# Logits in four column strips, and stage D dealt out one step earlier

## The chip, the cores and the metric

The kernel runs on 1 core of one Trainium2 chip. The metric is device time in microseconds of one execution; the value given for a kernel is the median of several runs.

## The reference

```python
X = np.fft.rfft(x, axis=1)                       # x: 8 x 2496 x 256
y = np.fft.irfft(X * (filt_r + 1j * filt_i)[None], n=2496, axis=1)
x = y.reshape(19968, 256)
# first mixture: 8 experts, 256 -> 1024 -> 256, one expert for a token
logits = x @ w_gate                              # 256 x 8
e = argmax(logits); gate = softmax(logits)[e]
x = gate * (relu(x @ w1[e]) @ w2[e])
# second mixture: the same with a skip: only where x @ w_skip > 0, and added to x
```

All is fp32. What matters for this change is the filter along the sequence and the 8 logits of each of the 19,968 filtered rows; the choice of an expert, the gate and the place of a row in its expert's region come from them.

## The kernel before

Instructions are written out for each engine by hand, with semaphores between them. Every engine works in program order, so a wait holds up everything behind it on that engine. `filter_stage` does the filter and the routing of the first mixture (the first 700 us or so); two `mixture_stage` follow, which nothing here changes.

**The filter** is a Fourier transform of length 2496 = 52 x 48, in four stages of fp32 matmuls per batch (8 batches). Stage A (`stage_a`, L849) is 12 matmuls of 104x104 by 512 columns, written to DRAM (`a_dram`) to be rearranged. Stages B (L863) and C (L877) have 13 steps each: B makes a pair of frequency blocks in `p_b`, VectorE multiplies them by the filter (`filter_b`, L716 to L725), C transforms back into `p_c`, ScalarE copies to `c_out` (`copy_c`, L633) and issues its store to `c_dram`. Stage D (`stage_d`, L887) is 12 matmuls of 104x104 by 512 columns from `c_in`, each giving two groups of 104 rows of the filtered x in `p_d`.

**What follows a D.** VectorE copies `p_d` to `rows` (`copy_d`, L733). TensorE transposes the two groups, in four pieces, to `p_t` (`transpose_d`, L899), ScalarE copies those to one of two buffers `row_t` (`copy_t`, L642), and `logits` (L915) multiplies: for each group and half of the 256 columns, the stationary operand is a 128x104 piece of `row_t` and the moving one is the 8 columns of `wg`. The result lies in `p_l` as 104 rows x 24 groups x 8.

**The order.** B and C of batch b and D of batch b-1 share a stretch, `stage_bcd(b, d, ...)`, in steps i = 0 to 15. Step i has on TensorE, in this order: B i (to 12), D i-2 (steps 2 to 13), transposes of D i-3, logits of D i-4, C i-1. VectorE has filter i, then copy_d i-2. ScalarE has copy_t i-3, then copy_c i-1. After the stretch come the 12 matmuls of A for batch b+2, with `ranks` (two small matmuls) after the seventh. The last batch's D runs alone behind the others, with `look_ahead` and `turn_ahead` (products of the second gate with w2 for the mixture) between its steps; its routing is in two halves of 12 groups.

**Routing.** When a batch's logits are complete, VectorE takes the maximum, the one-hot choice and the gate (`shift_logits`, `choose_expert`, `weigh_rows`), TensorE the ranks, VectorE the places (`sum_groups`, `place_rows`, `take_places`); GpSimd then scatters the 24 groups of `rows` by indirect DMA (L584) into the region of the first mixture. `rows` is one buffer: `copy_d` of the next batch waits, at every second step, for four groups of that scatter to have landed. Only the last batch has a buffer of its own, `end_rows`.

`look_ahead` (L960) already uses the array in column strips: a stationary operand of 32 columns writes to 32 of the 128 partitions of `p_b`, four such operands side by side.

**SyncE's queue** has, in this stretch: wait for the stores of A, load b_in 0; c_in 3 and 4, each behind a count of D matmuls; b_in 1; c_in 5; b_in 2 and 3, each behind a count of B steps. Stores of A and the loads of c_in 0 to 2 follow in A's stretch.

Of the kernel before, what the change touches and what calls it, by code (L numbers as in the profile page):

```python
# [323 lines left out]
def filter_stage(nc, keep, k, x_t, fr_t, fi_t, w_gate, c_ma, c_mb, c_mc, c_md, c_sign, c_ident, c_before,  # L324
# [12 lines left out]
    ROUNDS, H = sum_rounds(G), G // 2  # L337

# [3 lines left out]
    with ExitStack() as ctx:  # L342
# [15 lines left out]
        wg = sb("wg", [128, 2, E])  # L358
# [12 lines left out]
        row_t = sb("row_t", [128, 2, 4 * PA])  # L371
# [29 lines left out]
        p_l = ps("p_l", [PA, 512])[:, 0:G * E].rearrange("p (g e) -> p g e", e=E)  # L401

        p_l_end = p_c[1][:, 0:G * E].rearrange("p (g e) -> p g e", e=E)
# [18 lines left out]
        t_done, t_copied, logits_done = sem("t_done"), sem("t_copied"), sem("logits_done")  # L422
        shifted_ready, exp_done, chosen = sem("shifted_ready"), sem("exp_done"), sem("chosen")
# [9 lines left out]
        def sync(sp):  # L433
# [108 lines left out]
            sp.dma_start(wg[:], w_gate.rearrange("(c p) e -> p c e", c=2)).then_inc(consts_in, 16)  # L542
            sp.wait_ge(set_up, 5)
# [25 lines left out]
        def gpsimd(pool):  # L569
            nc.gpsimd.memset(k["ones"][:], 1.0).then_inc(set_up, 1)  # L570
            nc.gpsimd.memset(k["zero_rows"][:], 0.0).then_inc(set_up, 1)
            nc.gpsimd.memset(rows[:, :, D:], 0.0).then_inc(set_up, 1)
            pool.wait_ge(set_up, 3)

            nc.gpsimd.memset(k["zero_rows"][:, TOKEN:TOKEN + 1], BIG).then_inc(set_up, 1)
            nc.gpsimd.memset(wg2[:], 0.0).then_inc(set_up, 1)

            def scatter(t, source, places, lo=0, hi=G):
                pool.wait_ge(placed, t + 1)
                pool.sem_inc(passed, 1)  # L580
# [8 lines left out]
            pool.wait_ge(set_up, 5)  # L589
# [12 lines left out]
            for t, lo, hi in HALVES:  # L602
                scatter(t, end_rows, end_idx, lo, hi)
            for i in range(NC):
                pool.wait_ge(scattered[i], 16 * 4 * B)
            pool.wait_ge(zeros_stored, 16 * 2 * NB)
            pool.sem_inc(k["ready"][0], 1)

        def scalar(act):
# [81 lines left out]
            for gp in range(GP):  # L691
                copy_t(B - 1, gp)
                if gp == 6:
                    copy_ahead(1)
                    keep_ahead(1)
                if gp == 9:
                    exp(*HALVES[0])
            exp(*HALVES[1])
# [7 lines left out]
        def vector(dve):  # L706
# [29 lines left out]
            def beside_bcd(b, d):  # L736

                for i in range(UP + 1):
                    if i < UP:
                        filter_b(b, i)  # L740
                    if d is not None and 0 <= i - 2 < GP:
                        copy_d(d, i - 2)
# [10 lines left out]
            def shift_logits(t, lo=0, hi=G):  # L753
                link = Chain(dve, gate_step, CHAIN_A * t, t + 1)

                dve.wait_ge(logits_done, GP * (B - 1) + hi // 2 if hi - lo < G else GP * t + GP)
# [48 lines left out]
            dve.wait_ge(set_up, 5)  # L805
# [4 lines left out]
            dve.wait_ge(set_up, 9)  # L810
# [7 lines left out]
            dve.wait_ge(set_up, 10)  # L818
# [9 lines left out]
            for t, lo, hi in HALVES:  # L828
                if lo > 0:
                    shift_logits(t, lo, hi)  # L830
                    choose_expert(t, lo, hi)
                    weigh_rows(t, lo, hi)
                sum_groups(t, lo, hi)
                place_rows(t, lo, hi)
                take_places(t, lo, hi)
# [3 lines left out]
        def tensor(pe):  # L839
# [63 lines left out]
            def logits(b, gp):  # L903

                last = isinstance(b, int) and b == B - 1
                pe.wait_ge(t_copied, GP * b + gp + 1)
                if gp == 0 and past(b, 1):
                    pe.wait_ge(chosen, b)
                if last and 2 * gp == H:
                    pe.wait_ge(c_copied, UP * B)  # L910
                to = p_l_end if last and 2 * gp >= H else p_l
                for i in range(2):
                    for c in range(2):
                        at = (2 * i + c) * PA
                        mm = nc.tensor.matmul(to[:, 2 * gp + i], row_t[:, gp % 2, at:at + PA], wg[:, c],  # L915
                                              start=(c == 0), stop=(c == 1))
                mm.then_inc(logits_done, 1)
# [61 lines left out]
            pe.wait_ge(set_up, 5)  # L979
# [16 lines left out]
            for gp in range(GP + 2):  # L996
# [4 lines left out]
                if gp >= 2:  # L1001
                    logits(B - 1, gp - 2)
# [4 lines left out]
                if gp == 11:  # L1007
                    ranks(*HALVES[0])
            look_ahead(2)
# [699 lines left out]
```

## Time and profile before

| what | time |
|---|---|
| median of 3 runs | 2221.87 us (2212.61 to 2240.35) |
| the profiled execution | 2224.03 us, span 2222.3 us |
| TensorE matmul busy | 2015.5 us (91% of the span) |
| VectorE busy | 1197.8 us (54%) |
| ScalarE busy | 619.2 us (28%) |
| GpSimd busy | 622.3 us (28%) |
| `p_l` L915 on the chain that ended last | 3% of the span |
| `p_d` L887 | 5% |
| `p_c` L877 | 5% |
| `p_b` L863 | 4% |

Busy shares are means over stages with different limits. The chain that ended last is followed back from the last instruction, at each point to what released it, or to the instruction before it on its engine. An fp32 matmul is recorded as two, a transpose as one. The granted clock is given as a share of 2.4 GHz.

### The profile page before, as it was taken

Reading aid. Unit: us, or ns where it says so; the run is one execution under the profiler, and the core shown is the slowest. Engines: PE = TensorE matmul, PEld = TensorE weight load, DVE = VectorE, ACT = ScalarE, POOL = GpSimd, SP = SyncE. Lnnn points to the kernel's source line nnn. Section 1 sums busy time; section 2 is a strip of 40 time slices with the busy share of each in tenths; the row PEclk is TensorE's granted clock in tenths of the full one; section 3 lists DMA queues with packets and bytes.
Section 4 is the critical chain, followed back from the end, with each engine's and each line's share of the span. In section 5 each row is a group of like instructions: output and inputs, shape, how many; then the busy total and the mean of one; then the engine's idle time right before and its main releaser. Section 6 shows DMA issues by size and latency. Waiting matters only on the chain.

```text
span 2222.3 us, 43710 instructions
## 1 busy us (share of the span) xinstructions
PE 2015.5 (91%) x12465; PEld 1615.0 (73%) x12466; DVE 1197.8 (54%) x3121; ACT 619.2 (28%) x1078; POOL 622.3 (28%) x634
## 2 busy tenths in 40 slices
PE   5879999999983999999899999999998499999996
PEld 2344554455542998999799998999897488889985
DVE  2245656556644556565655656565655455554543
ACT  1312322332211223222323222222322233332422
POOL 1102244323444133233233224223233122121212
PEclk7778989998976999999999999999999699999998
DMA  8866678667552122121212212121112223332311
GB/s 242 261 193 198 187 210 251 209 184 228 146 190 85 49 69 69 52 75 46 79 48 72 68 63 66 57 75 45 60 33 93 67 87 100 93 113 75 98 30 49
DMA packets 160816, 245.13 MB, mean 110 GB/s; under 512 B 21499, under 2 KB 122096, under 8 KB 160767
## 3 DMA queue, kind: packets, MB, share of 16 engines
q1 hardware_dynamic: 105163, 157.90, 23.9%
q0 software_dynamic: 29760, 50.81, 7.0%
q10 hardware_dynamic: 25844, 35.79, 5.3%
q8 instruction: 28, 0.46, 0.1%
q14 instruction: 21, 0.17, 0.0%
HBM read 144.25 MB, written 126.64 MB: 122 GB/s over the span
## 4 chain that ended last, share of the span: by engine, by line
PE 83%; DMA 6%; DVE 4%; issue 4%; POOL 1%; ACT 1%; DVEq 1%; POOLq 0%; SPq 0%; ACTq 0%
PE mix_p_o L1582 30%; PE mix_p_h L1564 15%; PE mix_p_t L1564 14%; PE p_c L877 5%; PE p_d L887 5%; PE p_b L863 4%; PE mix_p_t L1553 3%; PE p_l L915 3%; PE p_c L849 2%; DMA a_dram<-a_out 2%; PE p_t L899 1%; DMA region<-rows,idx 1%; DMA c_dram<-c_out 1%; POOL region L584 1%; DVE scan L230 1%
## 5 line engine op out<-in xcount | busy, mean ns | idle before, releaser
L1582 PE MATMUL mix_p_o<-mix_w_hi,mix_h_hi 128*128 128x266 f32 (+1 forms) x1855 | 534.9, 288 | 17.6 <-DVE mix_rows L1514 7.8
L1582 PE MATMUL mix_p_o<-mix_w_hi,mix_h_lo 128*128 128x266 f32 (+1 forms) x1832 | 521.0, 284 | 0.0
L1582 PE MATMUL mix_p_o<-mix_w_lo,mix_h_hi 128*128 128x266 f32 (+1 forms) x1832 | 520.5, 284 | 0.0
L1319 POOL DMA_INDIRECT out<-mix_rows,mix_out_idx x252 | 250.1, 993 | 441.6 <-DVE mix_rows L1516 344.7
L1582 PEld LDWEIGHTS mix_p_o<-mix_w_hi,mix_h_hi 128*128 128x128 f32 x1855 | 349.7, 189 | 23.1 <-DVE mix_rows L1514 8.4
L1315 POOL DMA_INDIRECT region<-mix_rows,mix_next_idx x168 | 164.0, 976 | 654.6 <-DVE mix_rows L1514 610.0
L1582 PEld LDWEIGHTS mix_p_o<-mix_w_hi,mix_h_lo 128*128 128x128 f32 x1832 | 344.5, 188 | 2.5
L1582 PEld LDWEIGHTS mix_p_o<-mix_w_lo,mix_h_hi 128*128 128x128 f32 x1832 | 345.7, 189 | 0.0
L1375 ACT ACTIVATE mix_h_hi<-mix_p_h 128x512 fp32r<-128x512 f32 x252 | 150.5, 598 | 578.5 <-PE mix_p_h L1564 576.8
L584 POOL DMA_INDIRECT region<-rows,idx x168 | 172.3, 1025 | 404.5 <-issue 404.5
L1476 DVE SCALAR_TENSOR_TENSOR mix_h_lo<-mix_p_h,mix_h_hi 128x512 fp32r<-128x512 f32 x252 | 173.2, 690 | 81.3 <-ACT mix_h_hi L1375 74.2
L1476 DVE SCALAR_TENSOR_TENSOR mix_h_lo<-mix_p_t,mix_h_hi 128x512 fp32r<-128x512 f32 x252 | 170.1, 689 | 79.9 <-ACT mix_h_hi L1375 75.4
L1564 PE MATMUL mix_p_h<-mix_x_hi,mix_w_hi 128*128 128x512 f32 (+1 forms) x504 | 199.0, 395 | 13.9 <-DVE mix_x_lo L1413 9.5
L1564 PE MATMUL mix_p_h<-mix_x_hi,mix_w_lo 128*128 128x512 f32 (+1 forms) x504 | 198.0, 393 | 0.0
L1564 PE MATMUL mix_p_h<-mix_x_lo,mix_w_hi 128*128 128x512 f32 (+1 forms) x504 | 197.1, 391 | 0.0
L1375 ACT ACTIVATE mix_h_hi<-mix_p_t 128x512 fp32r<-128x512 f32 x252 | 150.8, 598 | 161.7 <-PE mix_p_t L1564 158.4
L1564 PE MATMUL mix_p_t<-mix_x_hi,mix_w_hi 128*128 128x512 f32 (+1 forms) x504 | 190.4, 378 | 3.0 <-DVE mix_h_lo L1476 3.0
L1564 PE MATMUL mix_p_t<-mix_x_hi,mix_w_lo 128*128 128x512 f32 (+1 forms) x504 | 192.6, 382 | 0.0
L1564 PE MATMUL mix_p_t<-mix_x_lo,mix_w_hi 128*128 128x512 f32 (+1 forms) x504 | 191.0, 379 | 0.0
L1514 DVE TENSOR_SCALAR mix_rows<-mix_p_o,mix_kept 128x266 f32 (+1 forms) x168 | 82.7, 494 | 192.6 <-PE mix_p_o L1582 183.1
L716 DVE TENSOR_TENSOR scaled<-p_b,filters 128x512 f32<-128x512 f32 x104 | 71.8, 691 | 200.5 <-PE p_b L863 197.9
L877 PE MATMUL p_c<-filtered,mc 64*96 64x256 f32 x832 | 130.6, 437 | 23.0 <-DVE filtered L725 16.3
(200 smaller groups left out, 2732.7 us busy)
## 6 DMA issues: line engine op xcount, KB each, us to landing
mix_xin<-region SPq DMA_DIRECT2D x65, 520.0 KB, 3.7
stage<-w SPq DMA_DIRECT2D x32, 1024.0 KB, 5.2
a_dram<-a_out SPq DMA_DIRECT2D x48, 416.0 KB
c_dram<-c_out ACTq DMA_DIRECT2D x104, 192.0 KB
c_in<-c_dram SPq DMA_DIRECT2D x48, 416.0 KB
stage<-x_t ACTq DMA_DIRECT2D x36, 416.0 KB
b_in<-a_dram SPq DMA_DIRECT2D x16, 768.0 KB, 5.8
region<-zero_rows SPq DMA_DIRECT2D x16, 520.0 KB, 3.5
```

The lines of the kernel that those rows point to most:

```text
L584: pool.indirect_dma_start(out=region[0], out_offset=bass.IndirectOffsetOnAxis(ap=places[:, g:g + 1], axis=0), in_=source[:, g], in_offset= ...
L716: nc.vector.tensor_tensor(scaled[:, up % 2, 0], parts, fr[:, 0:2] if up == 0 else both(fr[:, up + 1:up + 2]), ALU.mult)
L863: mm = nc.tensor.matmul(p_b[up % 2][i * HALF:(i + 1) * HALF, c * D:(c + 1) * D], mb[:, 2 * up + i, c], b_in[:, 2 * up + i], start=True, st ...
L877: mm = nc.tensor.matmul(p_cc[0:PB, i, 0:D], mc[at, up, c], filtered[at, up % 2, c], start=(c == 0), stop=(c == 1))
L887: nc.tensor.matmul(p_d[:], md[:], c_in[:, gp // 2 % NS_D, 2 * D * (gp % 2):2 * D * (gp % 2) + 2 * D], start=True, stop=True).then_inc(d_do ...
L1315: pool.indirect_dma_start(out=region[1], out_offset=bass.IndirectOffsetOnAxis(ap=next_idx[:, par, n:n + 1], axis=0), in_=rows[:, par, n, Y ...
L1319: pool.indirect_dma_start(out=out, out_offset=bass.IndirectOffsetOnAxis(ap=out_idx[:, par, n:n + 1], axis=0), in_=rows[:, par, n, Y:Y + D] ...
L1375: nc.scalar.activation(h_hi[:, f], p_h[f % 4], ACT.Relu).then_inc(h_hi_done, 1)
L1476: nc.vector.scalar_tensor_tensor(out=h_lo[:, f], in0=p_h[f % 4], scalar=0.0, in1=h_hi[:, f].bitcast(F32), op0=ALU.max, op1=ALU.subtract).t ...
L1514: ins = nc.vector.tensor_scalar(to, p_o[n % 2][:, 0:DX], gate, None, ALU.mult)
L1564: mm = nc.tensor.matmul(p_h[f % 4][:, 0:width], w[:, at], x[:, c, 0:width], start=(c == 0 and i == 0), stop=(c == 1 and i == 2))
L1582: mm = nc.tensor.matmul(p_o[n % 2][:, 0:DX], h[:, f, tok], w[:, f], start=(f == 0 and i == 0), stop=(f == chunks - 1 and i == len(products ...
```

## The change

**Logits.** `wg` is padded with zeros to 32 columns. Two D steps are taken together (q = 0 to 5, four groups of rows). `flat_logits` makes the padded `wg` the stationary operand (128x32) and a piece of `row_t` (104 columns) the moving one; the four groups go to four strips of 32 partitions of `p_flat`, with two products each for the halves of the 256 columns. ScalarE copies the 128x104 result to `flat` (`copy_flat`), and `logits` turns it back by one product: `flat` stationary (128x104), moving `strip`, the 32 columns of the identity that hold the 8 live rows of each strip. It lands in `p_l` as before. `row_t` has four buffers. `p_flat` is the last 104 columns of the bank of `p_l` (or of `p_c` for the last 12 groups of the last batch).

**D.** The stretch has steps 0 to 14. D is dealt out over steps 1 to 12, transposes over 2 to 13, flat_logits over the even steps 4 to 14, logits over the odd ones 5 to 13 with the last behind the loop. VectorE's copy_d and ScalarE's copy_t move with them.

**The last batch.** Same pairs; on VectorE the first half's choice, gate, sums and places stand one after another in the D steps 8 to 11, where before the sums and places came after the last copy_d; on TensorE its ranks come at step 10 instead of 11.

```diff
-        wg = sb("wg", [128, 2, E])
+        wg = sb("wg", [128, 2, SPAN])
-        row_t = sb("row_t", [128, 2, 4 * PA])
+        row_t = sb("row_t", [128, 4, 4 * PA])
+        flat = [sb(f"flat{i}", [128, PA]) for i in range(2)]
+        strip = k["ident"][:].rearrange("p (j l) -> p j l", j=PER)[:, :, 0:E]
...
-            sp.wait_ge(set_up, 5)
+            sp.wait_ge(set_up, 6)
+            sp.dma_start(wg[:, :, 0:E], w_gate.rearrange("(c p) e -> p c e", c=2)).then_inc(consts_in, 16)
+            nc.gpsimd.memset(wg[:], 0.0).then_inc(set_up, 1)
...
             def copy_t(b, gp):
                 act.wait_ge(t_done, GP * b + gp + 1)
-                if past(b, 1) or gp >= 2:
-                    act.wait_ge(logits_done, GP * b + gp - 1)
-                nc.scalar.activation(row_t[:, gp % 2], p_t[:, 0:4 * PA], ACT.Copy).then_inc(t_copied, 1)
+                if past(b, 1) or gp >= 4:
+                    act.wait_ge(flat_done, PAIRS * b + gp // 2 - 1)
+                nc.scalar.activation(row_t[:, gp % 4], p_t[:, 0:4 * PA], ACT.Copy).then_inc(t_copied, 1)
+            def copy_flat(b, q):
+                act.wait_ge(flat_done, PAIRS * b + q + 1)
+                if past(b, 1) or q >= 2:
+                    act.wait_ge(logits_done, PAIRS * b + q - 1)
+                nc.scalar.activation(flat[q % 2][:], p_flat[at_end(b, q)], ACT.Copy).then_inc(flat_copied, 1)
             def beside_bcd(b, d):                                  # ScalarE
-                for i in range(1, UP + 3):
-                    if d is not None and 0 <= i - 3 < GP:
-                        copy_t(d, i - 3)
+                for i in range(1, UP + 2):
+                    if d is not None and 0 <= i - 2 < GP:
+                        copy_t(d, i - 2)
+                    if d is not None and i >= 4 and i % 2 == 0:
+                        copy_flat(d, (i - 4) // 2)
...
             def beside_bcd(b, d):                                  # VectorE
-                    if d is not None and 0 <= i - 2 < GP:
-                        copy_d(d, i - 2)
+                    if d is not None and 0 <= i - 1 < GP:
+                        copy_d(d, i - 1)
...
+            def flat_logits(b, q):
+                pe.wait_ge(t_copied, GP * b + 2 * q + 2)
+                if q == 0 and past(b, 1):
+                    pe.wait_ge(chosen, b)
+                for c in range(2):
+                    for j in range(PER):
+                        at = (2 * (j % 2) + c) * PA
+                        mm = nc.tensor.matmul(p_flat[at_end(b, q)][j * SPAN:(j + 1) * SPAN], wg[:, c],
+                                              row_t[:, (2 * q + j // 2) % 4, at:at + PA], start=(c == 0), stop=(c == 1))
+                mm.then_inc(flat_done, 1)
+            def logits(b, q):
+                pe.wait_ge(flat_copied, PAIRS * b + q + 1)
+                to = p_l_end if at_end(b, q) else p_l
+                nc.tensor.matmul(to[:, 4 * q:4 * q + 4], flat[q % 2][:], strip,
+                                 start=True, stop=True).then_inc(logits_done, 1)
             def stage_bcd(b, d, banks_copied):
-                for i in range(UP + 3):
+                for i in range(UP + 2):
...
+                    if d is not None and 0 <= i - 1 < GP:
+                        stage_d(d, i - 1)
                     if d is not None and 0 <= i - 2 < GP:
-                        stage_d(d, i - 2)
-                    if d is not None and 0 <= i - 3 < GP:
-                        transpose_d(d, i - 3)
-                    if d is not None and 0 <= i - 4 < GP:
-                        logits(d, i - 4)
+                        transpose_d(d, i - 2)
+                    if d is not None and i >= 4 and i % 2 == 0:
+                        flat_logits(d, (i - 4) // 2)
+                    if d is not None and i >= 5 and i % 2 == 1:
+                        logits(d, (i - 5) // 2)
                     if 1 <= i <= UP:
                         stage_c(b, i - 1, banks_copied)
+                if d is not None:
+                    logits(d, PAIRS - 1)
...
             for gp in range(GP):                                   # VectorE, last batch
                 copy_d(B - 1, gp)
                 if gp == 8:
                     shift_logits(*HALVES[0])
+                    choose_expert(*HALVES[0])
                 if gp == 9:
-                    choose_expert(*HALVES[0])
+                    weigh_rows(*HALVES[0])
                 if gp == 10:
-                    weigh_rows(*HALVES[0])
+                    sum_groups(*HALVES[0])
+                if gp == 11:
+                    place_rows(*HALVES[0])
+                    take_places(*HALVES[0])
+            route(*HALVES[1])
```

## Rows read from the trace of the kernel before

**Rows 1.** The chain of waits in a middle step: start us, us, what.
```profile
371.30 1.04 PE p_d L887 x2
372.33 0.36 PE p_t L899 x4
372.69 0.65 PE p_l L915 x8
373.34 1.04 PE p_c L877 x8
374.38 1.01 PE p_b L863 x8
```

**Rows 2.** The chain of waits at the end of a batch.
```profile
401.01 1.06 PE p_c L877 x8
402.17 0.60 ACT c_out L633
402.92 0.32 ACTq L636
403.41 0.53 ACT row_t L642
403.98 0.90 PE p_l L915 x8
404.88 7.95 PE p_c L849 x14
```

**Rows 3.** The chain of waits at the start of D in one batch.
```profile
352.69 6.12 DMA region<-rows,idx
358.84 0.70 DVE rows L733
359.59 1.10 PE p_d L887 x2
```

**Rows 4.** The chain of waits: first and last of six stretches from landing to logits' end.
```profile
212.90 0.70 DVE rows L733
...
260.52 3.69 PE p_c L849 x8
...
565.99 0.70 DVE rows L733
...
611.87 0.37 DVE mx L196
```

**Rows 5.** The timeline of TensorE, strips of look_ahead: start us, us, instructions.
```profile
611.69 0.62 PE L960 MATMUL p_b<-stage,wg 128*32 128x512 f32 x2
611.70 0.62 PE L960 MATMUL p_b<-a_out,wg 128*32 128x512 f32 x2
612.14 0.60 PE L960 MATMUL p_b<-stage,wg 128*32 128x512 f32 x2
```

**Rows 6.** Instructions by line on ScalarE: busy us, mean ns, idle before.
```profile
L642 ACT ACTIVATE row_t<-p_t 128x416 f32<-128x416 f32 x96 | 49.7, 517 | 181.9 <-PE p_t L899 178.1 <-PE p_l L915 1.9 <-ACT c_out L633 1.8
L671 ACT ACTIVATE ahead<-p_c 128x160 f32<-128x160 f32 x4 | 1.2, 304 | 4.2 <-PE p_c L970 4.2
```

**Rows 7.** Busy time by stretch: PE, PEld, DVE, ACT, POOL; then the granted clock.
```profile
215.00:218.00 3.00, 3.00 (x14) 1.51 (x14) 1.18 (x3) 1.11 (x2) 2.15 (x3) 0.50 0.68 222
277.00:290.00 13.00, 13.00 (x46) 5.56 (x44) 6.47 (x13) 1.70 (x3) 10.03 (x10) 0.50 0.89 334
352.00:358.00 6.00, 6.00 (x22) 2.28 (x20) 2.25 (x5) 0.76 (x2) 4.65 (x5) 0.50 0.91 346
622.00:650.00 28.00, 24.08 (x88) 14.85 (x92) 4.15 (x6) 3.10 (x6) 21.39 (x22) 0.50 0.67 199
```

**Rows 8.** The timeline of TensorE at the first batch with D.
```profile
130.60 2.03 PE L877 MATMUL p_c<-filtered,mc 64*96 64x256 f32 x8 [0.55 <-DVE filtered L725]
```

**Rows 9.** The chain of waits in the last batch.
```profile
639.02 8.58 DMA b_in<-w_t
...
697.68 2.68 DMA region<-filters,end_idx
```

More of the change, by code:

```diff
@@ L337, in filter_stage, with at_end @@
     ROUNDS, H = sum_rounds(G), G // 2
+    PAIRS = GP // 2
+    def at_end(b, q):
+        return int(isinstance(b, int) and b == B - 1 and 4 * q >= H)
     HALVES = ((B - 1, 0, H), (B, H, G))
@@ L399, in p_a @@
             return p_c[gp % 2]
-        p_l = ps("p_l", [PA, 512])[:, 0:G * E].rearrange("p (g e) -> p g e", e=E)
-        p_l_end = p_c[1][:, 0:G * E].rearrange("p (g e) -> p g e", e=E)
+        p_ll = [ps("p_l", [128, 512])[:], p_cc[:, 1]]
+        p_l, p_l_end = (x[0:PA, 0:G * E].rearrange("p (g e) -> p g e", e=E) for x in p_ll)
+        p_flat = [x[:, 512 - PA:] for x in p_ll]
         p_p = ps("p_p", [128, 512])[:, 0:2 * G * E].rearrange("p (a g e) -> p a g e", a=2, e=E)
@@ L422, in filter_stage @@
         t_done, t_copied, logits_done = sem("t_done"), sem("t_copied"), sem("logits_done")
+        flat_done, flat_copied = sem("flat_done"), sem("flat_copied")
         shifted_ready, exp_done, chosen = sem("shifted_ready"), sem("exp_done"), sem("chosen")
@@ L541, in sync @@
             sp.dma_start(tok[:], c_tok).then_inc(consts_in, 16)
-            sp.dma_start(wg[:], w_gate.rearrange("(c p) e -> p c e", c=2)).then_inc(consts_in, 16)
-            sp.wait_ge(set_up, 5)
+            sp.wait_ge(set_up, 6)
+            sp.dma_start(wg[:, :, 0:E], w_gate.rearrange("(c p) e -> p c e", c=2)).then_inc(consts_in, 16)
             sp.dma_start(wg2[:, :, 0:E], w_gate2.rearrange("(c p) e -> p c e", c=2)).then_inc(wg2_in, 16)
@@ L587, in scatter @@
                     ).then_inc(scattered[g // 4], 16)
-            pool.wait_ge(set_up, 5)
+            pool.wait_ge(set_up, 6)
             pool.wait_ge(sign_in, 16)
@@ L692, in scalar @@
                 copy_t(B - 1, gp)
+                if gp >= 2 and gp % 2 == 0:
+                    copy_flat(B - 1, (gp - 2) // 2)
                 if gp == 6:
@@ L697, in scalar @@
                     exp(*HALVES[0])
+            copy_flat(B - 1, PAIRS - 1)
             exp(*HALVES[1])
@@ L736, in beside_bcd @@
             def beside_bcd(b, d):
-                for i in range(UP + 1):
-                    if i < UP:
-                        filter_b(b, i)
-                    if d is not None and 0 <= i - 2 < GP:
-                        copy_d(d, i - 2)
+                for i in range(UP):
+                    filter_b(b, i)
+                    if d is not None and 0 <= i - 1 < GP:
+                        copy_d(d, i - 1)
             def logits_of(lo):
@@ L754, in shift_logits @@
                 link = Chain(dve, gate_step, CHAIN_A * t, t + 1)
-                dve.wait_ge(logits_done, GP * (B - 1) + hi // 2 if hi - lo < G else GP * t + GP)
+                dve.wait_ge(logits_done, PAIRS * (B - 1) + hi // 4 if hi - lo < G else PAIRS * t + PAIRS)
                 shift(link, nc.vector, logits_of(lo)[:, lo:hi], mx[:, lo:hi], shifted[:, lo:hi], PA, hi - lo, shifted_ready)
@@ L804, in vector @@
             dve.wait_ge(consts_in, 16 * 6)
-            dve.wait_ge(set_up, 5)
+            dve.wait_ge(set_up, 6)
             for m in range(2):
@@ L809, in vector @@
             nc.vector.tensor_copy(k["ones_r"][:], k["ones"][:]).then_inc(set_up, 1)
-            dve.wait_ge(set_up, 9)
+            dve.wait_ge(set_up, 10)
             beside_bcd(1, 0)
@@ L817, in vector @@
             nc.vector.memset(end_rows[:, :, D:], 0.0).then_inc(set_up, 1)
-            dve.wait_ge(set_up, 10)
+            dve.wait_ge(set_up, 11)
             route(B - 2)
@@ L823, in vector @@
                     shift_logits(*HALVES[0])
+                    choose_expert(*HALVES[0])
                 if gp == 9:
-                    choose_expert(*HALVES[0])
+                    weigh_rows(*HALVES[0])
                 if gp == 10:
-                    weigh_rows(*HALVES[0])
[L828 to L835, printed above, removed]
+                    sum_groups(*HALVES[0])
[3 more added lines that the diff above has]
+            route(*HALVES[1])
             make_table(dve, nc, k, 0, table_buf, p_table, table_step, tiles_known, table_turned)
@@ L901, in transpose_d @@
                 mm.then_inc(t_done, 1)
[L903 to L907, printed above, removed]
+            def flat_logits(b, q):
+                pe.wait_ge(t_copied, GP * b + 2 * q + 2)
+                if q == 0 and past(b, 1):
                     pe.wait_ge(chosen, b)
-                if last and 2 * gp == H:
+                if at_end(b, q) and 4 * q == H:
                     pe.wait_ge(c_copied, UP * B)
[L911 to L917, printed above, removed]
+                for c in range(2):
[9 more added lines that the diff above has]
+                                 start=True, stop=True).then_inc(logits_done, 1)
             def stage_bcd(b, d, banks_copied):
-                for i in range(UP + 3):
+                for i in range(UP + 2):
                     if d is None and i == A_AT:
@@ L978, in tensor @@
             pe.wait_ge(consts_in, 16 * 6)
-            pe.wait_ge(set_up, 5)
+            pe.wait_ge(set_up, 6)
             stage_bcd(1, 0, 3 * GP)
@@ L1000, in tensor @@
                     transpose_d(B - 1, gp - 1)
-                if gp >= 2:
-                    logits(B - 1, gp - 2)
+                if gp >= 3 and gp % 2 == 1:
+                    flat_logits(B - 1, (gp - 3) // 2)
+                if gp >= 4 and gp % 2 == 0:
+                    logits(B - 1, (gp - 4) // 2)
                 if gp == 6:
@@ L1006, in tensor @@
                     turn_ahead(1)
-                if gp == 11:
+                if gp == 10:
                     ranks(*HALVES[0])
+            logits(B - 1, PAIRS - 1)
             look_ahead(2)
```

## The prediction

> **What bounds the kernel now.** I read the chain of waits first. In the middle of the spectral stage a step of B, C and D is one unbroken run of TensorE work [rows 1]: D 1.04 us, transposes 0.36, logits 0.65, C 1.04, B 1.01, 4.10 us together, and the next step begins where this one ends. No other engine is on the chain there, so what TensorE is spared in a step is spared in full. The logits take 8 recorded matmuls a step, two to each of four fp32 products, for only 8 columns each; they pay for loading 104 columns of weights. The chain leaves TensorE at two places. At a batch's end [rows 2] the last C ends at 402.07; ScalarE copies c_out, issues its store, copies the last row_t, and only then do the last logits run, to 404.88. At the start [rows 3] VectorE's first copy into `rows` waits for the scatter of the batch before (it lands at 358.81), and the second D (359.59) waits for that copy. VectorE and TensorE both work in program order, so all that is written behind these two stands still as well.
>
> Six batches start D behind such a landing. From the first copy into `rows` to the end of the last logits they take 279.8 us: the first 212.90 to 260.52, 47.6 us, the last 565.99 to 611.87, 45.9 [rows 4], the one of rows 2 and 3 46.0. The rest between batches (seven matmuls of A, ranks, placement on VectorE, scatter) isn't touched.
>
> **Part 1, logits by fours.** Two steps' logits, 2 x 0.65 = 1.31 us, become one `flat_logits` (8 products, 16 recorded matmuls of 104 columns, weights of 32 columns, four column strips) and one `logits` (one product, 2 records). The nearest rows for strips are those of look_ahead [rows 5]: strips start in twos 0.01 us apart and all four come round again after 0.45 us, about the 0.43 that 2 x 512 columns take at 2.4 GHz: four run at once and their weight loads cost nothing visible. At 104 columns that is 16/4 x 2 x 104/2.4 GHz = 0.35 us. The upper end is that strips gain nothing: 16 records at the spacing of the old logits, 0.65/8 = 0.082, are 1.31. I take 0.6, nearer to look_ahead, which is the same shape but for the moving width, and keep 0.25 for the start of a new shape and for loads that a short stream may not cover. The last product: 2 records of 104 weight columns at 0.082 to 0.1 are 0.2. A pair thus costs 0.8 (ends 0.55 and 1.5) for 1.31: **-0.51**. Five pairs of a batch lie in the run of full steps: -2.55.
>
> The Trainium skill (TensorEngine Tiling, Key Properties) has the array drain when the tiling mode changes, and this change adds one more mode to every second step; by look_ahead's rows that is less than the 0.25 allowed above. The same skill (TensorE: Matmul & The Clock Gate, Part 3) says that weight loads overlap running matmuls only where row groups differ, and column strips share theirs; look_ahead at 512 columns shows no such cost, and by the rule a flat would be 16 loads of 2 x 32 columns, some 0.4 us, dearer.
>
> ScalarE gains six copies of 104 columns a batch: 0.30 us as the nearest copy (160 columns), less than the 0.52 of row_t's 416 [rows 6], so I take 0.27. ScalarE has a gap in each step, and nothing waits closely for it, except at the end. `row_t` now has four buffers, so copy_t waits for nothing new. The extra memset on GpSimd and SyncE's wait for it before the w_gate load are single instructions long before the first logits, behind constants that load anyway: nothing (if late, a microsecond).
>
> **Part 2, the batch's end.** The last step has C, then flat_logits, a copy, the last product. From C's end: c_out's copy and store as now (ScalarE free 1.34 us after C's end, where copy_t starts at 403.41), copy_flat 0.27, its semaphores 0.1, last product 0.2: 1.95. Before it was 404.88 - 402.07 = 2.8, of which the last transposes (0.36) now stand ahead of C. **-0.5** a batch. New stall: the last product waits for copy_flat, and A's first matmul and the softmax wait behind it. The 1.34 of ScalarE alone are the lower bound, and the upper is no gain at all.
>
> **Part 3, D one step earlier.** Everything of D moves: matmul, copy, transposes, SyncE's later c_in loads (each waits for a D two or four matmuls back, which moves with it) and their queue neighbours, the b_in loads, which still wait for a B. c_in's first loads land during A, well before. For the six batches behind a scatter the landing does not move, since nothing ahead of it does. The first D runs free in the gap ahead of C 0; but the second D, blocked until the landing, now stands behind B 2 instead of B 3, and on VectorE filter 2 now stands behind the blocked copy. So at the landing one B (1.01) and one C (1.04) that were hidden in the wait are still to do: **+2.05** a batch. This cancels what dealing D out earlier seems to bring: one step fewer in all, but the step saved was one without a wait. In sum per batch at full clock: -2.55 - 0.5 + 2.05 = -1.0, 45.0 us from landing to end.
>
> **Part 4, the clock.** Before the landing TensorE now has nothing from the end of B 2 on, some 6 us. In the profile it was then working at half clock: 6.00 us busy of 6.00 at a granted 0.50 from 352 to 358 (1.2 GHz), and back at 2.4 when the second D started [rows 7]: it paid for its slowness inside the wait. Idle instead, it will start D at 1.2 GHz. What a low spell costs is half of its length. Lengths seen: 3 us (215 to 218), 6 (352 to 358), 13 (277 to 290, TensorE fully busy throughout), and all of 622 to 650 in the last batch [rows 7]. I take 6.8 us, **+3.4**, for five of the six, and 2.4 for the last, whose work ahead of the landing runs closest to it. Bounds: 0 (clock kept) and 6.5 (13 us). Six batches: 6 x 45.0 + 19.4 = 289.4 against 279.8, **+9.6** (some of the old ones had already paid for half clock, which is in the 279.8).
>
> **Part 5, the first and the last batch.** Batch 0 has no scatter to wait for and C 0 comes only 0.55 us after B [rows 8]: at most that half a microsecond of D 0 is free; pairs -2.55, the end -0.5 twice over as it ran at half clock there: **-4**. In the last batch D runs alone at half clock, where a pair saves 1.0: two pairs' worth of logits lie ahead of D 5, whose end frees the c_in buffer and so SyncE's w_t loads, 8.58 us to landing, for which look_ahead(1) waits [rows 9]. All that is 2 us earlier. Behind it the first half's placement moves into the loop, ranks one step earlier; but weigh_rows now waits for the exponential ahead of copy_d(10), and each copy_d ahead of the scans waits for a D, so of that only 0.3 remains. From there 24 scatters follow one another on GpSimd, the last at 697.68 [rows 9], and the mixture starts behind them. Together **-2.3**.
>
> **Sum.** +9.6 - 4 - 2.3 = +3.3 on the profiled 2224.03. Around the span of 2222.3 lie 1.7 us that stay. The median of the three runs is 2.2 lower, so 2225 by that; of this I take off one for bcd ends that feed A a little sooner after dense work, and say **2224 us**: no change.
>
> **Rivals.** *The clock holds*, or returns at once. D 0 now runs in the gap that first lets it fall. For it: D 0 now runs in the gap between B 1 and C 0, so the engine is busier just ahead of the wait; against: the spells of rows 7, one of which lasted through 28 us of work. Then six batches cost 270 instead of 279.8: -9.8 - 4 - 2.3 = -16, **2206**. Chance 0.18.
> *The strips don't overlap at 104 columns* (slower): the place is flat_logits, priced at 1.31 with the last product 0.2, so a pair 1.5 instead of 0.8. 7 x 6 + 3 = 45 pairs on the path. It decides from 1.1 us a pair on, where the batch at full clock gains nothing (1.31 - 0.2). At a middling 1.3, +0.5 each: +22, **2246**. For it: each record has its own load, and a stream of 87 ns hides less than one of 427. Against: rows 5. The Trainium skill's rule of row groups, named in part 1, would lead here. Chance 0.18.
> *Long spells*: 10 us instead of 6.8 adds 1.6 x 6, **2234**. For it 277 to 290. Chance 0.10.
> That D isn't really dealt out earlier can't be: the loops' bounds all move together. It can be earlier without effect, which is part 3. The forecast itself, 2216 to 2232, has 0.48; the rest, 0.06, is the spread between executions (2212.61 to 2240.35 before).
>
> **Range and chances.** 2204 to 2244 takes in half-overlapping strips and the held clock, leaving out the worst of the strips. 2%, about what a measurement of this kernel can tell from no change, is 44 us: neither the best nor the usual worst case gets there. Faster 0.01, same 0.96, slower 0.03.
>
> **What would show it.** Right: in a middle step pair, flat at 0.5 to 0.7 us and last product 0.2; the second D still directly behind the copy that ends the wait, with B 3 and C 1 after it; TensorE idle for some 6 us ahead and at 1.2 GHz for 5 to 9 after; 48 to 49 us from landing to the last product, 1.9 from last C to it; look_ahead(1) 2 us earlier against its batch's start. Wrong: D's matmuls at 0.5 us each right after the wait (then 2206); records of flat 0.08 apart (then 2246); or the landing itself coming earlier or later, which I hold fixed.

## The result: 14 us faster, and the profile after

The changed kernel takes 2207.38 us (median of 13 runs, 2202.49 to 2211.63), the one before 2221.25 (13 runs, 2212.61 to 2240.35). The ratio is 0.9937, with a 95% interval of 0.9921 to 0.9952. I had forecast no change, 2224 us; the time lies in the range, but the kernel gained 14 us where the sum said that it would lose 2.

The profiled execution took 2202.5 us, with a span of 2200.7. That is 4.9 below the median, and the profile of before was 2.8 above its own: of the 21.5 us between the two profiles, 7.7 are scatter, which the ledger below has to find.

**A middle pair of steps.** The chain of waits (start us, us, what):

```profile
364.53 1.01 PE p_b L880 x8
365.55 1.04 PE p_d L904 x2
366.58 0.36 PE p_t L916 x4
366.94 0.49 PE p_l L930 x16
367.44 1.04 PE p_c L894 x8
368.47 1.01 PE p_b L880 x8
369.49 1.04 PE p_d L904 x2
370.52 0.36 PE p_t L916 x4
370.88 0.12 PE p_l L938 x2
```

B, C, D and the transposes are to the hundredth those of [rows 1]. The flat product is 16 records in 0.49 us, 0.03 each, and the last product 0.12: 0.61 for a pair, where two steps' logits were 1.31. The pair is 0.69 shorter and still one unbroken run of TensorE work.

**The end of a batch.** The chain of waits:

```profile
384.27 1.12 PE p_c L894 x8
...
385.49 0.60 ACT c_out L643
...
386.24 0.32 ACTq L646
...
386.73 0.27 ACT flat L658
...
387.04 0.37 PE p_l L938 x2
```

From the last C's end (385.39) to the last product's (387.41) it is 2.0 us; it was 2.8 [rows 2]. The flat product itself runs beside ScalarE and isn't on the chain.

**The start of D behind a scatter.** The timeline of TensorE (start us, us, instructions, idle before and its releaser):

```profile
403.32 1.11 PE L894 MATMUL p_c<-filtered,mc 64*96 64x256 f32 x8 [1.34 <-DVE filtered L746]
404.36 1.08 PE L880 MATMUL p_b<-b_in,mb 96*64 96x256 f32 x8
412.65 2.04 PE L904 MATMUL p_d<-c_in,md 104*104 104x512 f32 x2 [7.20 <-DVE rows L754]
...
415.31 2.03 PE L894 MATMUL p_c<-filtered,mc 64*96 64x256 f32 x8
417.26 1.66 PE L880 MATMUL p_b<-b_in,mb 96*64 96x256 f32 x8
418.85 1.11 PE L904 MATMUL p_d<-c_in,md 104*104 104x512 f32 x2
```

This is the picture that the prediction drew. TensorE has nothing for 7.2 us, since the second D now stands ahead of B 3; it went idle at full clock (C in 1.11) and comes back at half (C in 2.03), until a B at 417.26 is under way (it takes 1.66, and 1.08 at full clock). The busy times by stretch say the same (PE, PEld, DVE, ACT, POOL, then the granted clock):

```profile
411.00:418.00 7.00, 5.35 (x18) 2.74 (x20) 3.34 (x6) 1.11 (x2) 5.48 (x6) 0.50 0.81 297
419.00:458.00 39.00, 38.55 (x330) 21.32 (x330) 26.46 (x50) 13.51 (x27) 10.50 (x11) 1.00 0.67 187
388.00:404.00 16.00, 14.66 (x52) 5.64 (x52) 10.87 (x34) 7.38 (x13) 2.18 (x2) 1.00 0.68 215
```

The third of them had no line in the prediction. It is A's stretch behind a batch's end, at full clock. In the kernel before, the same place ran at half at first. TensorE's timeline of before there:

```profile
404.74 8.09 PE L849 MATMUL p_c<-stage,ma 104*104 104x512 f32 x14
```

and of after, the same 14 records (from the start of the first to the start of the last it is 7.50 us before and 6.05 after):

```profile
387.33 6.64 PE L866 MATMUL p_c<-stage,ma 104*104 104x512 f32 x14
```

### Where the time went, from profile to profile

Stretches as in the prediction (from the first copy into `rows` to the end of the last logits; scatter: the first instruction of a batch's scatter on GpSimd), us:

| piece | before | after | difference | forecast |
|---|---|---|---|---|
| start of the kernel to batch 1's first B | 126.4 | 120.6 | -5.8 | 0 |
| from there to the end of batch 0's logits | 59.35 | 49.95 | -9.4 | -4 |
| the seven pieces between stretches (A, ranks, places, scatter, landing) | 155.8 | 150.0 | -5.8 | -1 |
| the six stretches of batches 1 to 6 | 279.7 | 281.0 | +1.3 | +9.6 |
| last batch, copy into its rows to its scatter | 46.4 | 43.8 | -2.6 | -2.3 |
| the rest | 1554.7 | 1555.5 | +0.8 | 0 |

The first row is most likely scatter between executions: all that the diff puts ahead of that point is a memset and a load of `wg`, which the slowest start, 128.7 us, has too. It was -4.4 before anything that the diff touches had run (the end of A for the first batch lies at 25.6 before and 21.2 after, behind the first stores to `a_dram`), and over the 12 profiles of this study batch 1's first B starts anywhere from 120.6 to 128.7. One thing keeps this from being settled: the five earliest starts, 120.6 to 124.6, are the five profiles of kernels with the strips and all of D early, and the other seven lie at 125.1 to 128.7. No run shows a reason for it. Without this row the profiles differ by 15.7, near the 13.9 of the medians. So three rows are to be explained: 5.4 us more from the first batch than forecast, 4.8 between the stretches, 8.3 in them.

### The profile page after: what moved, and what is told of

It reads as the page before. It is cut to its first block, busy times and chain, and to the rows that moved or that the text cites. A ratio compares the mean times of both kernels' runs of the same rounds, so it can differ in the third digit from the quotient of the medians.

```text
span 2200.7 us, 44036 instructions
## 1 busy us (share of the span) xinstructions
PE 1953.4 (89%) x12561; PEld 1556.8 (71%) x12562; DVE 1197.5 (54%) x3121; ACT 631.6 (29%) x1126; POOL 618.4 (28%) x635
## 4 chain that ended last, share of the span: by engine, by line
PE 81%; DMA 6%; issue 4%; DVE 4%; POOL 1%; ACT 1%; DVEq 0%; SPq 0%; POOLq 0%; ACTq 0%
PE mix_p_o L1611 30%; PE mix_p_h L1593 15%; PE mix_p_t L1593 15%; PE p_c L894 5%; PE p_d L904 5%; PE p_b L880 4%; PE mix_p_t L1582 3%; PE p_c L866 2%; DMA a_dram<-a_out 2%; PE p_t L916 1%; DMA region<-rows,idx 1%; DMA c_dram<-c_out 1%; PE p_l L930 1%; POOL region L594 1%; ACT c_out L643 0%
## 5 line engine op out<-in xcount | busy, mean ns | idle before, releaser
L1593 PE MATMUL mix_p_h<-mix_x_hi,mix_w_hi 128*128 128x512 f32 (+1 forms) x504 | 199.2, 395 | 14.3 <-DVE mix_x_lo L1442 9.6
L904 PE MATMUL p_d<-c_in,md 104*104 104x512 f32 x192 | 115.9, 688 | 51.3 <-DVE rows L754 34.4
```

The lines of the kernel that those rows point to most:

```text
L904: nc.tensor.matmul(p_d[:], md[:], c_in[:, gp // 2 % NS_D, 2 * D * (gp % 2):2 * D * (gp % 2) + 2 * D], start=True, stop=True).then_inc(d_do ...
L1593: mm = nc.tensor.matmul(p_h[f % 4][:, 0:width], w[:, at], x[:, c, 0:width], start=(c == 0 and i == 0), stop=(c == 1 and i == 2))
```

## The experiments

**Theory**: the parts are as the prediction had them. The strips gain, D's earlier place costs, because it takes a B and a C out of a wait and leaves TensorE to restart at half clock; only the sizes are off. **Rival 1**: dealing D out earlier is itself a gain, and the strips matter little. **Rival 2**: the gain lies in the first batch or in the last one's reorder. Ratios below are to the kernel before as it was timed beside each run (medians 2219.24, 2223.15 and 2218.84), with 95% intervals.

### The change once more

> The changed kernel once more, for a second profile on the chip of the kernels below. In the first profile the B of batch 1 started at 120.6 us, 5.8 us earlier than before the change, though nothing ahead of it is changed. Theory 1 (that start varies between executions, and the change is worth about 16 us): it moves by some us here, and what follows it stays: 44 us for the first D stretch, 47.5 for the next four, 6.05 for the seven matmuls of A. Rival (the early start belongs to the change): 120 to 121 again, and a time 20 us below before. Time by theory 1: 2203 to 2210.

2205.57 us, ratio 0.9925 (0.9896 to 0.9954). The stretches of b1 to b5 are 46.6 to 46.9, that of b6 44.31. The six-stretch pattern repeats.

### Each half of the change alone

`strips_late_d` is the changed kernel with D where it was before:

```diff
-                    if d is not None and 0 <= i - 1 < GP:
-                        stage_d(d, i - 1)
-                    if d is not None and 0 <= i - 2 < GP:
-                        transpose_d(d, i - 2)
...
+                    if d is not None and 0 <= i - lag < GP:
+                        stage_d(d, i - lag)
+                    if d is not None and 0 <= i - lag - 1 < GP:
+                        transpose_d(d, i - lag - 1)
...
```

(`lag` is 2; flat_logits, logits, copy_d, copy_t and copy_flat one step later with it; 16 steps.)

> Only the logits by strips, D at the steps 2 to 13 as before. Theory 1: each of the six stretches takes 46.0 - 5 x 0.69 + 0.3 (the last flat has no C to hide its copy) = 43 us against 46.0, nothing lost to the clock; with first and last batch some -22 us, 2197 to 2203: faster than the whole change (2207). Rival (early D carries the gain): -5 to -12, 2209 to 2216, slower than the whole change.

`early_d_only` is the kernel before, with its old logits, and D one step earlier:

```diff
-                        stage_d(d, i - 2)
+                        stage_d(d, i - 1)
...
-                        transpose_d(d, i - 3)
+                        transpose_d(d, i - 2)
...
-                        logits(d, i - 4)
+                        logits(d, i - 3)
```

> Only D one step earlier, the logits as before the change. Theory 1 (behind a scatter the early D is a loss: one B and one C come out of the wait, and TensorE restarts at half clock): each stretch from landing to last logits takes 47.6 + 5 x 0.69 = 51 us, against 46.0 before, so 5 x 5 = +25 us, less up to 10 at the first batch: 2232 to 2245, slower than before. Rival (the early D is what gained, by its first batch and by a clock held in A): 2205 to 2218, faster than before.

| kernel | median us | ratio | stretches of b1 to b6 |
|---|---|---|---|
| strips, D late | 2197.08 (6 runs) | 0.9893 (0.9858 to 0.9929) | 43.2, 43.4, 46.2, 44.6, 43.0, 46.2 |
| old logits, D early | 2231.01 (12) | 1.0052 (1.0026 to 1.0079) | 49.1, 49.7, 50.1, 50.2, 50.3, 47.3 |
| both | 2205.57 (7) | 0.9925 (0.9896 to 0.9954) | 46.6, 46.6, 46.9, 46.8, 46.7, 44.3 |

Rival 1 falls: D early alone makes the kernel slower (by 12 us), and the strips alone are worth 22 us. Beside the strips the cost of the early D is 8.5 us on the medians, with overlapping intervals, but the six stretches show it: 281.0 and 277.8 us in the two profiles of the change, 266.4 with D late. The two halves multiply to 0.9944, the whole change measured 0.9925, within both intervals. The timeline of the kernel with old logits and D early:

```profile
418.53 1.08 PE L862 MATMUL p_b<-b_in,mb 96*64 96x256 f32 x8
426.95 2.03 PE L886 MATMUL p_d<-c_in,md 104*104 104x512 f32 x2 [7.33 <-DVE rows L733]
...
429.61 2.03 PE L876 MATMUL p_c<-filtered,mc 64*96 64x256 f32 x8
431.56 1.86 PE L862 MATMUL p_b<-b_in,mb 96*64 96x256 f32 x8
433.36 1.10 PE L886 MATMUL p_d<-c_in,md 104*104 104x512 f32 x2
```

The wait and the half clock are there without any strip. With the strips and D late, the chain of waits at a batch's end shows a price that the whole change doesn't pay:

```profile
314.35 1.06 PE p_c L897 x8
...
315.51 0.60 ACT c_out L643
...
316.75 0.53 ACT row_t L652
...
317.32 0.61 PE p_l L933 x16
...
317.95 0.27 ACT flat L658
...
318.26 0.37 PE p_l L941 x2
```

Two copies of ScalarE and the flat product stand one behind the other after the last C: 3.2 us to 318.63, where the changed kernel has 2.0 and before had 2.8. So D's earlier step does bring 1.2 us at each end, and takes more at each start.

### D late for the first batch only

```diff
+                lag = 2 if isinstance(d, int) and d == 0 else 1
```

> The whole change, but batch 0's D at the steps 2 to 13; all other batches as in the change. Theory A (the early D 0 fills TensorE ahead of C 0 and so brings the full clock back at once, where before B, C and D ran at half clock until 140 us): the first stretch goes from 44.3 us back to 46 or 47 and its low-clock time from 0 to 3 us or more, time +5 to +8 against the whole change, 2212 to 2216. Theory B (it is only where the clock's changes happened to fall in that execution): within 2 us of the whole change.

2208.39 us (12 runs), 0.9943 (0.9923 to 0.9964), 2.8 above the change's 2205.57; the intervals overlap. In the profile (of the second-longest execution of the twelve, 2213.42 us) batch 0 took 55.2 us from batch 1's first B to its last logits, where the change has 50.0 and before 59.35. But `strips_late_d`, whose batch 0 is written the same, has 51.0 there, and `fill_wait` (below), whose batch 0 is that of the change, has 52.3. TensorE is at half clock at that point, and when it comes back differs between executions. That part of the 9.4 us comes from D 0's new place is likely; how much stays open.

### The last batch's reorder undone

VectorE's order and the ranks of the first half as before, the rest as changed:

```diff
                 if gp == 8:
                     shift_logits(*HALVES[0])
-                    choose_expert(*HALVES[0])
                 if gp == 9:
-                    weigh_rows(*HALVES[0])
+                    choose_expert(*HALVES[0])
...
```

> The whole change, but in the last batch VectorE's and TensorE's order of the first half's routing as before (choice, gate and ranks a step later, sums and places after the last copy). By the prediction's working the new order is worth 0.3 us and the strips the rest of the last batch's gain: the first scatter of the last batch comes within 1 us of the changed kernel, counted from the batch's first copy (43.8 us there). Rival (the reorder is the 2.7 us that the last batch gained): it comes 2 to 3 us later, 46 us or more.

2210.48 us (5 runs), 0.9948 (0.9928 to 0.9967), 0.9937 for the change. From the copy into the last batch's rows to its scatter it takes 43.4 us; the change has 43.8 and, in its second profile, 43.5, before has 46.4. The reorder is worth nothing that these show, and the 2.6 us are the strips', less what is scatter: `early_d_only`, whose last batch is written as before, has 45.5. Rival 2 falls for the last batch. For the first batch it stands in part: 9.4 us of the profile's gain lie there.

### Filling the wait

If the half clock behind the wait is its price, work in the wait must take it away. Matrix products whose results nobody reads stand ahead of the second D, for the batches 1 to 5:

```diff
+                    if d is not None and i == 2 and past(d, 1) and not (isinstance(d, int) and d == B - 2):
+                        for _ in range(17 if isinstance(d, int) and d == B - 3 else 28):
+                            nc.tensor.matmul(p_pp[0:PA, 384:512], md[:], k["ident"][0:PA, :], start=True, stop=True)
```

`fill_wait` has 18 of them (12 for batch 5), `fill_whole_wait` 28 (17).

> The whole change, with matmuls that nobody reads ahead of the second D: 18 of 104 weights by 128 columns (12 for batch 5), some 5 us of TensorE's wait for the scatter. Theory 1 (after that wait TensorE runs 5 to 7 us at half clock, which costs 2.5 to 3.5 us a batch): the stretches of batches 1 to 5 fall from 47 us to 44, low-clock time in them to 0; -15 us, 2188 to 2193. Rival (those stretches are long for another reason, or the filling runs past the landing): 46 us or more, 2203 to 2215.

2203.87 us (6 runs), 0.9905 (0.9883 to 0.9928). The dose was too small, since I had taken the products for longer than they are. The timeline of TensorE:

```profile
409.82 4.18 PE L951 MATMUL p_p<-ident,md 104*104 104x128 f32 x36
418.08 2.04 PE L905 MATMUL p_d<-c_in,md 104*104 104x512 f32 x2 [4.08 <-DVE rows L755]
```

One costs 0.23 us, together 4.2, and 4.1 us of idleness were left: D still restarts at half clock. This run alone decides nothing.

> The kernel with filling matmuls again, now 28 of them (17 for batch 5). The first filling was 18 at 0.23 us each, 4.2 us, and left 4.1 us of idle; the clock fell later than before, but it fell. 28 are 6.5 of the 7.2 to 8.2 us. Theory 1: no low-clock time in the stretches of batches 1 to 5, 44.0 to 44.5 us each instead of 47: -13 us against the whole change, 2189 to 2195. Rival (the level after a wait has another cause than the wait): 46 us or more again, 2200 to 2208.

2191.14 us (6 runs, 2184.6 to 2197.99), 0.9882 (0.9858 to 0.9906). The timeline:

```profile
396.21 1.08 PE L881 MATMUL p_b<-b_in,mb 96*64 96x256 f32 x8
397.23 6.36 PE L951 MATMUL p_p<-ident,md 104*104 104x128 f32 x56
404.86 1.11 PE L905 MATMUL p_d<-c_in,md 104*104 104x512 f32 x2 [1.27 <-DVE rows L755]
...
406.25 1.11 PE L895 MATMUL p_c<-filtered,mc 64*96 64x256 f32 x8
```

With 1.3 us of idleness D and everything behind it runs at full clock. All six stretches are 44.3 to 44.6, none with any time at half clock, where the change has 46.9 to 47.7 in five: 2.6 to 3.1 us each, 14.3 together (11.2 by its second profile). The medians say 14 to 16, the ratios 10 to 12. That shows the price of the clock by taking it away, and the length of a stretch without it: 44.4, where part 3 had 45.0.

### Only the first D early

Here I looked for the best of both: D 0 in the gap ahead of C 0, all else of D late (the edit against `strips_late_d`).

```diff
+                    if d is not None and i == 1:
+                        stage_d(d, 0)
-                    if d is not None and 0 <= i - lag < GP:
+                    if d is not None and 1 <= i - lag < GP:
```

> Strips, with only D 0 ahead of C 0; D 1 to 11 and VectorE's copies at the late steps. Theory 1 (the gain of an early D is the clock held by D 0 in the gap ahead of C 0, its loss the B and C pulled out of the wait; D 0 alone gives the first without the second): the four stretches of batches 1 to 5 at 43 us with no or little low clock, first C at full clock; 2190 to 2197, at or below the strips alone (2197). Rival (D 0 early does nothing where C 0 waits anyway): as strips alone, 2197 +- 2, with low-clock spells inside stretches as frequent.

2204.29 us (6 runs; the profiled one, 2212.29, is the slowest), 0.9910 (0.9890 to 0.9930). The second D is again behind B 3, but the stretches are 45.1 to 47.8, longer than with all of D late in four of six. The timeline:

```profile
341.91 1.08 PE L883 MATMUL p_b<-b_in,mb 96*64 96x256 f32 x8
347.99 2.04 PE L907 MATMUL p_d<-c_in,md 104*104 104x512 f32 x2 [5.00 <-DVE rows L755]
349.82 0.90 PE L919 MATMUL p_t<-ident,rows 104*128 104x104 f32 x4
350.65 2.03 PE L897 MATMUL p_c<-filtered,mc 64*96 64x256 f32 x8
```

Everything ahead of the wait now runs at full clock, and everything behind it at half, until a B at 352.60 is under way. With all of D late the order is the other way round in the batches 1 and 2 (batch 5 has no half clock, and 3, 4 and 6 pay behind the landing). That kernel's timeline at batch 2:

```profile
266.49 2.02 PE L897 MATMUL p_c<-filtered,mc 64*96 64x256 f32 x8 [2.38 <-ACT a_out L627]
268.44 1.97 PE L883 MATMUL p_b<-b_in,mb 96*64 96x256 f32 x8
...
276.17 1.12 PE L907 MATMUL p_d<-c_in,md 104*104 104x512 f32 x2
```

The engine had idled a little longer ahead of C 0 (2.38 us, where the kernel with D 0 early has 1.21), fell to half clock there, and had paid for most of it before the landing. My expectation was wrong because it took the half clock for a cost of the wait's length alone; filling the small gap moved the fall from a place where it is free to one where it isn't. The six stretches are 274.6 us here, with 37.1 us of half clock in them, and 266.4 with all of D late, with 18.2. In the ratios (0.9910 and 0.9893) the difference is 4 us, inside the intervals, so the loss is shown for the stretches and not for the whole.

### The last C behind the last transposes

The 3.2 us at the end of `strips_late_d` can be had without moving D: C 12 (and its copy) one step later, behind the transposes of D 11.

```diff
-                    if 1 <= i <= UP:
+                    last_c = UP if d is None else UP + 1
+                    if 1 <= i < UP:
                         stage_c(b, i - 1, banks_copied)
+                    if i == last_c:
+                        stage_c(b, UP - 1, banks_copied)
```

> The kernel with only D 0 early, and the last C one step later, behind the last transposes, so that it covers the copy that the last flat waits for. Theory 1: the end of a batch from 3.1 to about 2.0 us after the work ahead of it, and seven matmuls of A in 6.05 us everywhere instead of 7.5 in some batches: -1 to -2.5 us a batch against the kernel with only D 0 early, 2180 to 2190. Rival (the store of the last C, a microsecond later, delays the c_in loads and takes it back): within 2 us of the kernel with only D 0 early.

`d0_early_c_last`, the kernel above with this edit: 2201.33 us (6 runs), 0.9898 (0.9879 to 0.9917). The ends are as short as expected, but the time is not, as the stretches keep their half clock (272.4 us for the six, 36.3 of them at half).

> Strips with D at the old, late steps, and the last C one step later (without D 0 early, which moved the clock's fall out of the wait into the stretch). Theory 1: stretches of batches 1 to 5 at 42 us where the clock holds, A's seven matmuls in 6.05 us; the low spell starts ahead of C 0 and is over, or mostly, by the landing: 2188 to 2196, below strips alone (2197). Rival (without the late tail's dip the clock falls elsewhere, or the late store takes it back): 2196 to 2202.

`strips_late_c_last`, all of D late with this edit: 2189.14 us (6 runs, 2184.28 to 2201.86), 0.9881 (0.9854 to 0.9908), 26 (by the ratio) to 30 us (by the medians) below the kernel before and 10 to 18 below the change: with the filled wait the best of the study. The chain of waits at the end of a batch:

```profile
447.89 1.06 PE p_c L899 x8
...
448.97 0.60 ACT c_out L643
...
449.60 0.32 ACTq L646
...
450.02 0.27 ACT flat L658
...
450.33 0.37 PE p_l L943 x2
```

1.75 us from the last C to the end (2.04 in the batches 1 to 3; the change has these values at the same batches, within 0.02), and the stretches are 42.9 to 44.4. The six sum to 261.0 us, with 8.2 at half clock. `d0_early_c_last` differs by D 0 alone and has 272.4, which is the clearest sign of what filling the small gap costs; the ratios of the two (0.9881 and 0.9898) again don't separate them. Both remedies together, this kernel with its waits filled, were not measured. At the start of D its timeline has:

```profile
399.36 2.02 PE L899 MATMUL p_c<-filtered,mc 64*96 64x256 f32 x8 [2.77 <-DVE filtered L749]
...
403.22 2.04 PE L909 MATMUL p_d<-c_in,md 104*104 104x512 f32 x2
...
408.86 1.10 PE L909 MATMUL p_d<-c_in,md 104*104 104x512 f32 x2
```

Half clock from the first C on and full at the second D.

**A's clock.** These kernels also tell where the gain between the stretches is from. The seven matmuls of A behind a batch's end take 6.05 us at full clock and 7.5 to 7.6 when some of them run at half (from the start of the first record to the start of the last). `d0_early_rest_late` has the long end and 7.59, 7.59 and 7.51 in three batches; `d0_early_c_last` differs from it by the last C alone, has the short end, and 6.05 in every batch. The change (2.0 us), `early_d_only` (where the last product follows C at once) and `strips_late_c_last` have short ends too, and 6.05 everywhere; the kernel before has 8.5, 6.0, 7.5, 7.5 and 7.5. A long end doesn't always pay: `strips_late_d` has 7.5 and 7.5 behind its first two ends of 3 us and 6.05 behind the next three. But of the 44 ends of 2.04 us or less that have A behind them, over all the profiles, none has half clock in those seven matmuls. So a shorter wait of TensorE at the end gains twice: by itself, and, where the clock would have fallen, by 1.4 us of A behind it.

## Why the prediction was wrong

**Part 1, logits by fours: right, 0.2 us a pair too dear.** Flat product 0.49 for 0.6, last product 0.12 for 0.2: a pair saves 0.69, five pairs 3.45 where the sum had 2.55. The rule by which a load doesn't hide where row groups are shared (the Trainium skill, TensorE: Matmul & The Clock Gate, Part 3) would have added 0.4 us; 16 records in 0.49, against the 0.35 of bare streaming, leave no room for it. No more than 0.14 is left for the change of tiling mode either. ScalarE's copy took 0.258 (0.27). The rival of strips that don't overlap is dead.

**Part 2, the batch's end: right.** 2.0 us where 1.95 was forecast. The new stall sits where it was put, behind copy_flat.

**Part 3, D one step earlier: right in what happens.** The second D stands directly behind the copy that ends the wait, with B 3 and C 1 after it, and D early alone is slower. At full clock a stretch went from 45.8 (before's b6) to 44.3, -1.45 where the sum had -1.0. Of the 8.3 us missed in the six stretches this is 4: 6 x (45.0 - 44.3).

**Part 4, the clock: right for five batches, wrong for the sixth.** TensorE idle for 7.2 us, restarting at half clock for 6.2 to 7.3 (6.8 forecast). The cost is 3.0 a batch (281.0 less 6 x 44.32, divided by five), 3.4 forecast. The sixth, b6, has 0.5 us at half clock and no cost, where I took 2.4. Together 15.1 instead of 19.4, the other 4 of the 8.3.

**"The rest between batches isn't touched": the step that failed.** This effect was missing from the prediction but for one microsecond, and cost it 4.8 us; of the other misses, the first batch (5.4) and the six stretches (8.3), the mechanism was there and the size was wrong. I saw that ends would feed A sooner after dense work and took off one microsecond for all six. It is 1.4 us of A in three batches and 2.5 at batch 0 (from the last logits to the scatter 16.5 us before, 14.0 after), 6.7 together, of which the pieces between the stretches keep 5.8. [rows 2] had the evidence: 14 records of A in 7.95 us, at 0.57 each, are not full clock, and I read that row only for its start. The unsettled part is how much each batch would have given in another execution, since before's own batch 1 has 6.03.

**Part 5: the last batch right** (-2.6 for -2.3), with its 0.3 for the reorder not to be seen. **The first batch was mis-sized**: -9.4 where I had -4. I priced D 0 at half a microsecond and left the clock at half, as [rows 8] shows it. In the timeline of after C 0 took 1.11 us and not 2.03, and all behind it ran at full clock:

```profile
124.36 1.11 PE L894 MATMUL p_c<-filtered,mc 64*96 64x256 f32 x8 [0.36 <-DVE filtered L746]
```
As told above, how much of this is the change's and how much the execution's stays open: D late in this batch alone costs 2.8 us on the medians, within the error.

**The chances.** "The clock holds, 2206" came nearest in time at 0.18, for the wrong reason: the clock didn't hold. The forecast had the mechanism of the stretches and was undone by three misses, all on one side. That the time still lies in the range is owed to the range's width (40 us). What I called bounds were bounds of each term; for the pieces between the stretches there was only the one microsecond.

## What to carry to other kernels

A reorder is judged by what stands inside a wait before and after it. Dealing D out one step earlier shortened the schedule by a step and made the kernel 12 us slower, because the step it saved was cheap and the work that it pulled out of the wait was not.

A low clock is free where it elapses inside a wait and costs about half of its length behind it (here 3.0 us for 6.2 to 7.3). So look where it starts, not only how long it is, and read the rows before and after each gap of TensorE, on both sides of the stretch under change. Where a wait can't be removed, filling it (28 products of 128 columns a batch) or keeping real work in it does the same: both reached some 2190 us.

The end of a stretch can be worth more than its length when dense work follows it: here 0.8 us less of waiting brought 1.4 us more in three batches.

## What the hardware showed that I had not expected

- Four column strips overlap even for streams of 104 columns: 16 recorded matmuls in 0.49 us, 0.03 each, the same four-wide running as at 512 columns [rows 5].
- A gap of 7.2 us brings back half clock for 6 to 7 us of work, while one of 1.3 us (after 6.4 us of small products) brings none. A gap of 4.1 us after 4.2 us of such products still brought it.
- Making TensorE busier ahead of a wait can cost time: with D 0 in the gap ahead of C 0, work at half clock moved from ahead of the landing to behind it (stretches 45.1 to 47.8 instead of 43.0 to 46.2).
- The first 120 us differ by up to 8 us between the profiles, of kernels that do the same work there; a single pair of profiles can be off by that much. Why is open.
